# Even products of the transform in fp32 on tables split by row parity, with sums and differences taken in the banks

### What is the reference?

```python
def reference(x, moe_w_gate, moe_w_val, moe_w_out, moe2_w_in, moe2_w_out):
    X = np.fft.fft(x, axis=1)                    # x: (2, 3008, 256), over the rows
    x = np.fft.fft(X, axis=2).real.reshape(6016, 256)
    gate = 1.0 / (1.0 + np.exp(-(x @ moe_w_gate)))      # 256 x 1536
    x = (gate * (x @ moe_w_val)) @ moe_w_out            # 1536 x 256
    h = x @ moe2_w_in                                   # 256 x 2048
    return (h * np.cos(h)) @ moe2_w_out                 # 2048 x 256
```

### What was edited?

The rows of an even table are grouped so that, for frequencies n and their mirror images, the even rows' part is added and the odd rows' part enters with its sign turned. The tables `tev` keep half the columns (190 and 188 in place of 378 and 376) and one fp32 copy in place of a high and a low one. Bank EV[u][0] collects one parity of rows for both q, EV[u][1] the other (row tile 1 is cut into two halves of 64 rows). ScalarE copies the first bank to `es`, and VectorE writes sums and differences back to the banks (`mirror`). The high and low parts of the folded even data fall away, and with them `even_x_hi` and `even_x_lo`. The last row's even part is gathered by GpSimd with signs, so that `move_low` and `add_nyq` go. The weight chunks are turned in the groups 0 to 2, 3 and 4, and 5; `xoh` and `xol` get four buffers each; the order of work changes on all engines. The host code builds the new tables and reorders the output.

```diff
-UK = max(FU)
+EH = (FU[1] // 2 + 1, FU[2] // 2)
...
+NX = 4
...
+    TURNED = [banks[i:i + 2] for i in (0, 2, 6, 0, 2, 0)]
+    FREED = {3: 0, 4: 1, 5: 3}
     turns = draw[:, :].rearrange("p (h n) -> p h n", h=HALVES)
     PX, QX, PH, QH = banks[4:8]
     X_OF, H_OF = (PX, QX), (PH, QH)
-    EV = banks[0:4]
+    EV = [[banks[1], banks[0]], [banks[3], banks[2]]]
...
-        for m, (done, count) in enumerate(((x_in[0], 16), (x_in[1], 16), (x_in[0], 32))):
+        for m, (done, count) in enumerate(((x_in[1], 16), (x_in[0], 32), (x_in[1], 32))):
             pool.wait_ge(done, count)
             pool.dma_start(todd[:, m, :, :, :].rearrange("p c s n -> p (c s n)"), todd_in[m]).then_inc(odd_in[m], 16)
+        pool.wait_ge(x_in[0], 48)
         for i in range(2 * M):
-            if i == M:
-                pool.wait_ge(w_done, 8)
-                pool.wait_ge(sums, 4)
-            pool.dma_start(tev[:, i // M, i % M, :, :, :].rearrange("p c s n -> p (c s n)"), tev_in[i]).then_inc(ev_in[i], 16)
-
-        for b in range(B):
-            pool.wait_ge(xe_lo, M * b + M)
-            nc.gpsimd.tensor_copy(xn[:, :, :, :, b].rearrange("k m u p -> k p m u"), xe[:, b, :, :, 2:4, P - 1]).then_inc(nyq_x_cp, 1)
+            pool.dma_start(tev[:, i // M, i % M, :, :].rearrange("p c n -> p (c n)"), tev_in[i]).then_inc(ev_in[i], 16)
...
         def odd_x_hi(i):
             act.wait_ge(seq_s, i + 1)
             act.wait_ge(seq_d, i + 1)
-            if i >= 2:
-                done, count = ((odd_used, 1), (odd_used, 2), (odd_h, 2), (odd_used, 3))[i - 2]
-                act.wait_ge(done, count)
-            nc.scalar.activation(xoh[:, i % 2, :, :, :], gg[:, :, 1:3, :], ACT.Copy).then_inc(xo_hi, 1)
-
-        def even_x_hi(i):
-            act.wait_ge(mid_s, i + 1)
-            act.wait_ge(mid_d, i + 1)
-            nc.scalar.activation(xe[:, i // M, 0, i % M, :, :], ff[:, :, :], ACT.Copy).then_inc(xe_hi, 1)
+            if i >= NX:
+                act.wait_ge(odd_used, i - NX + 1)
+            nc.scalar.activation(xoh[:, i % NX, :, :, :], gg[:, :, 1:3, :], ACT.Copy).then_inc(xo_hi, 1)
...
         def even_hi(b, n):
-            u, q = orders[b][n]
-            act.wait_ge(e_done, 4 * b + n + 1)
+            u, q = n % 2, n // 2
+            act.wait_ge(e_mix, 8 * b + (2, 4, 7, 8)[n])
             act.wait_ge(w_done, 2 * WCH)
             act.wait_ge(blank, 2)
-            nc.scalar.activation((ph, qh)[q][rows(q), col(b, 1 + u)], EV[2 * u + q][rows(q), 0:FU[1 + u]], ACT.Copy).then_inc(e_hi, 1)
+            nc.scalar.activation((ph, qh)[q][rows(q), col(b, 1 + u)], EV[u][q][rows(q), 0:FU[1 + u]], ACT.Copy).then_inc(e_hi, 1)
+
+        def even_copy(b, u):
+            act.wait_ge(e_half, 2 * b + u + 1)
+            if b:
+                act.wait_ge(e_mix, 8)
+            nc.scalar.activation(es[:, u, 0:2 * EH[u]], EV[u][0][:, 0:2 * EH[u]], ACT.Copy).then_inc(e_cp, 1)
...
         turned_hi(0)
-        turned_hi(1, (0,))
+        turned_hi(1)
+        odd_x_hi(0)
+        turned_hi(2)
         turned_lo(0)
-        turned_hi(1, (1,))
-        odd_x_hi(0)
-        turned_hi(2, (0,))
         turned_lo(1)
-        even_x_hi(0)
-        turned_hi(2, (1,))
+        odd_x_hi(1)
         turned_hi(3, (0,))
         turned_lo(2)
         turned_hi(3, (1,))
-        odd_x_hi(1)
-        even_x_hi(1)
         turned_hi(4, (0,))
+        odd_x_hi(2)
+        turned_hi(4, (1,))
         turned_lo(3)
-        turned_hi(4, (1,))
-        odd_x_hi(2)
+        odd_x_hi(3)
+        turned_lo(4)
         turned_hi(5, (0,))
-        even_x_hi(2)
+        odd_x_hi(4)
         turned_hi(5, (1,))
-        turned_lo(4)
         turned_lo(5)
         copy_h(0)
-        odd_x_hi(3)
-        even_hi(0, 0)
-        even_x_hi(3)
-        even_hi(0, 1)
-        even_lo(0, 0)
+        odd_x_hi(5)
+        even_copy(0, 0)
         odd_hi(0, (0,))
-        even_lo(0, 1)
+        even_copy(0, 1)
         odd_hi(0, (1,))
-        odd_x_hi(4)
-        even_x_hi(4)
-        even_hi(0, 2)
-        even_hi(0, 3)
-        even_lo(0, 2)
-        even_lo(0, 3)
+        for n in range(4):
+            even_hi(0, n)
+        for n in range(4):
+            even_lo(0, n)
 
         def out1_hi(i):
             act.wait_ge(o1_in[i], 16)
             nc.scalar.activation(wo[:, i, 0, :, :], stage1(i), ACT.Copy, scale=SCALE1).then_inc(o1_hi, 1)
 
-        odd_x_hi(5)
-        even_x_hi(5)
-        act.wait_ge(e_done, 4)
-        act.wait_ge(nyq_x_cp, 1)
         out1_hi(0)
-        copy_h(1)
+        for u in range(2):
+            even_copy(1, u)
         even_hi(1, 0)
         even_hi(1, 1)
+        copy_h(1, (0,))
         even_lo(1, 0)
         even_hi(1, 2)
         even_lo(1, 1)
         even_hi(1, 3)
         even_lo(1, 2)
         even_lo(1, 3)
+        copy_h(1, (1,))
...
         def fold_quarter(i):
             dve.wait_ge(seq_s, i + 1)
             dve.wait_ge(seq_d, i + 1)
-            if i:
-                dve.wait_ge(xe_lo, i)
-            quarter = ff[:, :, :].rearrange("p (a s) n -> p a s n", a=2)
+            quarter = xe[:, i // M, i % M, :, :].rearrange("p (a s) n -> p a s n", a=2)
             ends = gg[:, :, 0:4:3, :]
             nc.vector.tensor_tensor(quarter[:, :, 0, :], ends[:, 0, :, :], ends[:, 1, :, :], ALU.add).then_inc(mid_s, 1)
             nc.vector.tensor_tensor(quarter[:, :, 1, :], ends[:, 0, :, :], ends[:, 1, :, :], ALU.subtract).then_inc(mid_d, 1)
 
         def odd_x_lo(i):
             dve.wait_ge(xo_hi, i + 1)
-            nc.vector.tensor_tensor(xol[:, i % 2, :, :, :], gg[:, :, 1:3, :], xoh[:, i % 2, :, :, :].bitcast(F32), ALU.subtract).then_inc(xo_lo, 1)
-
-        def even_x_lo(i):
-            dve.wait_ge(xe_hi, i + 1)
-            nc.vector.tensor_tensor(xe[:, i // M, 1, i % M, :, :], ff[:, :, :], xe[:, i // M, 0, i % M, :, :].bitcast(F32), ALU.subtract).then_inc(xe_lo, 1)
+            nc.vector.tensor_tensor(xol[:, i % NX, :, :, :], gg[:, :, 1:3, :], xoh[:, i % NX, :, :, :].bitcast(F32), ALU.subtract).then_inc(xo_lo, 1)
+
+        def mirror(b):
+            def one(u, q, minus):
+                w = EH[u]
+                if q:
+                    dve.wait_ge(e_mix, 8 * b + ((2, 4), (5, 6))[minus][u])
+                nc.vector.tensor_tensor(EV[u][q][:, minus * w:minus * w + w], es[:, u, q * w:q * w + w], EV[u][1][:, q * w:q * w + w],
+                                        (ALU.add, ALU.subtract)[minus]).then_inc(e_mix, 1)
+
+            for u in range(2):
+                dve.wait_ge(e_cp, 2 * b + u + 1)
+                dve.wait_ge(e_done, 2 * b + u + 1)
+                for minus in range(2):
+                    one(u, 0, minus)
+            for minus in range(2):
+                for u in range(2):
+                    one(u, 1, minus)
...
-        fold_rows(0)
-        fold_cols(0)
-        fold_half(0)
-        fold_quarter(0)
-        odd_x_lo(0)
...
+        for i in range(XT):
+            fold_rows(i)
+            fold_cols(i)
+            fold_half(i)
+            fold_quarter(i)
+            if i < XT - 1:
+                odd_x_lo(i)
+        combine(0)
+        odd_x_lo(5)
+        odd_rest(0, range(2))
+        mirror(0)
+        odd_rest(0, range(2, 4))
         def out1_lo(i):
             dve.wait_ge(o1_hi, i + 1)
             nc.vector.scalar_tensor_tensor(wo[:, i, 1, :, :], stage1(i), SCALE1, wo[:, i, 0, :, :].bitcast(F32), ALU.mult, ALU.subtract).then_inc(o1_lo, 1)
 
-        odd_x_lo(5)
-        even_x_lo(5)
-        odd_rest(0, range(4))
         dve.wait_ge(wn_in, 32)
         nc.vector.tensor_tensor(wn[:, :], wnh[:, :], wnl[:, :], ALU.add).then_inc(wn_sum, 1)
         out1_lo(0)
+        mirror(1)
         combine(1)
...
+                if not b and m == 1:
+                    pe.wait_ge(wt_lo, 6)
                 if b and m == 0:
                     pe.wait_ge(f_out, 2 * q + 2)
                 if b and m == 1:
...
-        def even_part(b, n, ms):
-            u, q = orders[b][n]
-            k = 2 * u + q
-            if ms[0] == 0:
-                if b:
-                    pe.wait_ge(e_lo, k + 1)
-                else:
-                    pe.wait_ge(wt_lo, 2 * WCH - (2, 2, 1, 0)[k])
+        def even_part(b, u, ms):
+            half, w = P // 2, EH[u]
             for m in ms:
-                pe.wait_ge(xe_lo, b * M + m + 1)
+                if m == 0 and b:
+                    pe.wait_ge(e_lo, u + 3)
+                elif m == 0:
+                    pe.wait_ge(wt_lo, (12, 10)[u])
+                pe.wait_ge(mid_s, b * M + m + 1)
+                pe.wait_ge(mid_d, b * M + m + 1)
                 pe.wait_ge(ev_in[u * M + m], 16)
-                slot = (u, 3 - u)[q]
-                for i, (p, s) in enumerate(((0, 0), (0, 1), (1, 0))):
-                    done = nc.tensor.matmul(EV[k][:, 0:FU[1 + u]], xe[:, b, p, m, slot, :], tev[:, u, m, q, s, 0:FU[1 + u]],
-                                            start=m == 0 and i == 0, stop=m == M - 1 and i == 2)
-            if ms[-1] == M - 1:
```

(173 more changed lines are left out.)

### What did one profiled run look like?

How to read it: one execution, slowest core, us unless ns; L and a number is a source line. 1 busy time by engine, 2 the same in 40 slices (tenths; PEclk the granted TensorE clock), 3 DMA queues, 4 the chain that set the end, 5 groups by cost and what they waited for, 6 DMA issues and landing times.

```text
span 951.1 us, 14340 instructions
## 1 busy us (share of the span) xinstructions
PE 944.8 (99%) x4147; PEld 773.3 (81%) x4147; DVE 740.1 (78%) x1152; ACT 591.7 (62%) x1068; POOL 648.7 (68%) x523
## 2 busy tenths in 40 slices
PE   9999999999999999999999999999999999999998
PEld 5788888888888888888888888888888888888886
DVE  5889988888888988998766767676676677667666
ACT  4565545545555454555677677777767767767765
POOL 3037878889888889799476666756656665765552
PEclk9999999999999999999999999999999999999999
DMA  9940211211211300303700200110020011001001
GB/s 374 334 100 1 67 45 45 84 43 44 83 55 32 124 35 22 126 25 123 270 1 1 81 7 1 43 45 1 1 87 1 0 44 44 1 1 44 1 1 44
DMA packets 24273, 59.02 MB, mean 62 GB/s; under 512 B 7822, under 2 KB 14618, under 8 KB 23450
## 3 DMA queue, kind: packets, MB, share of 16 engines
q1 hardware_dynamic: 22636, 51.10, 15.0%
q0 software_dynamic: 1440, 7.02, 1.9%
q10 hardware_dynamic: 144, 0.26, 0.1%
HBM read 38.14 MB, written 20.24 MB: 61 GB/s over the span
## 4 chain that ended last, share of the span: by engine, by line
PE 91%; DVE 1%; issue 0%; ACT 0%; DVEq 0%; ACTq 0%
PE bank L1233 24%; PE bank L1171 20%; PE bank L1253 9%; PE bank L1255 9%; PE bank L1254 9%; PE bank L1206 7%; PE bank L1207 7%; PE bank L1208 7%; DVE gv L971 0%; DVE bank L1009 0%; DVE gl L975 0%; DVE yo L1037 0%; DVE rem L963 0%; ACT sn L685 0%; DVE val L916 0%
## 5 line engine op out<-in xcount | busy, mean ns | idle before, releaser
L435 POOL TENSOR_TENSOR gl<-gv,gh 128x502 fp32r<-128x502 f32 x189 | 241.2, 1287 | 183.8 <-ACT gh L693 183.8
L417 POOL TENSOR_TENSOR al<-act_,ah 128x502 fp32r<-128x502 f32 x144 | 189.5, 1337 | 4.7 <-ACT ah L599 4.7
L971 DVE TENSOR_TENSOR gv<-sn,bank 128x502 f32<-128x502 f32 x192 | 129.7, 676 | 50.7 <-ACT sn L685 48.5
L693 ACT ACTIVATE gh<-gv 128x502 fp32r<-128x502 f32 x192 | 118.4, 617 | 81.1 <-DVE gv L971 80.8
L963 DVE SCALAR_TENSOR_TENSOR rem<-rnd,bank 128x502 f32<-128x502 int32 x192 | 125.4, 673 | 55.6 <-ACT rnd L678 55.1
L599 ACT ACTIVATE ah<-act_ 128x502 fp32r<-128x502 f32 x144 | 89.5, 625 | 107.6 <-PE bank L1208 47.0
L412 POOL TENSOR_TENSOR act_<-gate,val 128x502 f32<-128x502 f32 x72 | 113.5, 1576 | 61.5 <-DVE val L916 57.8
L685 ACT ACTIVATE sn<-rem 128x502 f32<-128x502 f32 x192 | 119.0, 620 | 52.4 <-DVE rem L963 52.4
L1253 PE MATMUL bank<-gh,wo 128*128 128x502 f32 x384 | 150.0, 391 | 0.1
L1255 PE MATMUL bank<-gh,wo 128*128 128x502 f32 x384 | 149.7, 390 | 0.0
L1254 PE MATMUL bank<-gl,wo 128*128 128x502 f32 x384 | 149.5, 389 | 0.0
(11 more groups left out here) (129 smaller groups left out, 1718.3 us busy)
## 6 DMA issues: line engine op xcount, KB each, us to landing
xin<-xq SPq DMA_DIRECT2D x6, 1032.0 KB, 8.5
x_d<-xr SPq DMA_DIRECT2D x6, 1004.0 KB, 3.8
xr<-x_d SPq DMA_DIRECT2D x6, 1004.0 KB, 5.0
out<-yo SPq DMA_DIRECT2D x10, 502.0 KB, 2.8
tev<-tev_d POOLq DMA_DIRECT2D x6, 756.0 KB, 11.1
wo_d<-wot SPq DMA_DIRECT2D x8, 512.0 KB, 2.6
wo<-wo_d SPq DMA_DIRECT2D x8, 512.0 KB, 4.6
w_d<-w2t SPq DMA_DIRECT2D x4, 896.0 KB, 4.7
```

The lines of the kernel that those rows point to most:

```text
L417: nc.gpsimd.tensor_tensor(al[:, f % 2, s, :], act_[:, s, :], ah[:, f % 2, s, :].bitcast(F32), ALU.subtract).then_inc(a_lo, 1)
L435: nc.gpsimd.tensor_tensor(gl[:, e, :], gv[:, e, :], gh[:, e, :].bitcast(F32), ALU.subtract).then_inc(g_lo, 1)
L971: nc.vector.tensor_tensor(gv[:, e, :], sn[:, e % 2, :], bank_of(q, (C11, C12, C22, CHAIN)[e]), ALU.mult).then_inc(gvs, 1)
```

### How fast was the old version?

| what | value |
|---|---|
| device time, median of 3 | 952.93 us (952.62 to 953.49) |
| profiled execution: its own time, its span | 952.9 us, 951.1 us |
| PE (TensorE matmul) busy | 944.8 us, 99% |
| DVE (VectorE) busy | 740.1 us, 78% |
| ACT (ScalarE) busy | 591.7 us, 62% |
| POOL (GpSimd) busy | 648.7 us, 68% |
| granted TensorE clock | full speed in every slice |
| chain of waits that ended last | PE 91% |
| 10 to 20, 20 to 30, 30 to 40 us: PE busy, DMA rate | 10.00, 10.00, 9.95 us; 422, 420, 422 GB/s |
| 80 to 90, 90 to 100, 100 to 110 us: DVE busy | 10.00, 10.00, 10.00 us |

### Did it help?

Run time stayed within half a per cent, up by 0.22%.

| | before | after |
|---|---|---|
| device time, median (8 runs each) | 953.39 us | 955.35 us |
| ratio of after to before | | 1.0022, 95% interval 1.0013 to 1.0031 |
| profiled execution: its span | 951.1 us | 953.5 us |
| PE busy, 10 to 50 us | 39.55 us | 37.70 us |
| DVE busy, 10 to 50 us | 33.41 us | 36.38 us |

The change made the kernel slower by 2.0 us (955.35 - 953.39), which is 0.2% and clear of the interval. The two traces part in three places.

The account below looks back on a forecast made before the run. The prediction took VectorE's start of layer one to bound the gain, with most of TensorE's 5.1 us saving lost in waits. It took 1.1 us from 952.9 us to get 951.8 us, range 949.5 to 954.5.

Parts of the forecast that it names:

- Less TensorE work, 5.1 us: TensorE's even products in the transform: 72 matmuls costing 13.1 us become 24 slots of 0.33 us, 8.0 us in all.
- Most of it is lost in waits, about 3 us: Transform: TensorE's saving mostly goes to waits on the first combine and each batch's serial copy, mirror and low parts.
- VectorE decides what reaches the end: Start of layer one: VectorE's first tile, at 58.18 us before, and not TensorE's saving sets the gain.
- The last low part comes near 57 us: End of the transform: the second batch's last even low part was expected near 57 us.
- starts near 58 again: VectorE's first tile of layer one, with combine's second half awaiting a ScalarE copy placed last: start near 58 us.
- VectorE's idle 0.56 us between its first tiles and some tenths of its start come back, 1.1 us: VectorE at layer one's start: regained idle time plus a slightly earlier start, the whole 1.1 us gain counted on.
- The way to the other side, 955.5 us: Strongest slower case: sixth chunk's late high part and serial mirror start layer one 3 us later; slower by over 0.2%: 0.15.

### Why was the prediction wrong?

The prediction said 951.8 us, range 949.5 to 954.5, with faster by over 0.2% at 0.37 and slower at 0.15. Measured were 955.35 us beside 953.39: slower by 0.2% where a gain was forecast.

**Main cause.** On ScalarE the change puts one copy behind the last two low parts of the transform. That copy of a bank feeds the second half of combine, VectorE's sums and differences of the second batch's odd products, and combine precedes layer one on VectorE. VectorE's first tile of layer one then starts at 60.81 us in place of 58.18, and VectorE is the engine that holds TensorE in the first chunk: TensorE's longest wait there grew from 0.39 to 1.18 us. With this one copy moved ahead of the two low parts the changed kernel took 953.37 us (ratio to before 1.0003, interval 0.9994 to 1.0012); with the copy moved behind them the kernel before took 955.42 us (1.0022, 1.0013 to 1.0031), just what the change took. The rest of the change, as it stands, made no difference outside that interval of 0.1% either way.

**Step by step.**
- *Less TensorE work, 5.1 us: 24 slots of 0.33 us, each one fp32 matmul or a pair of halves on 64 rows.* Right in kind, too large: the even products went from 13.1 to 9.25 us, 3.9 us less. The halves do run side by side, and within a run of one shape a slot took 0.32 us, as scaled down from 512 columns. Left out were the changes between matmuls on 128 rows and on 64, about 0.2 us each, eight in all, which bring the mean slot to 0.385 us.
- *Most of it is lost in waits, about 3 us: for the first combine, which frees the odd banks, and for the serial mirror of each batch.* Right in the sum, not in every part. TensorE began layer one at 57.04 us, before at 57.10. The mirrored sums cost it 1.8 us in the first batch and 0.4 in the second. The first combine ended at 43.0 us, not near 41, but TensorE reached that point only at 42.2 and no wait for it is recorded. In its place came 1.3 us for the sixth weight chunk's second high part. VectorE had work from 9.59 to 47.6 us without a wait: with that high part moved earlier on ScalarE the kernel took 955.36 us, and TensorE's wait of 1.11 us for it became two of 0.67 and 0.61.
- *VectorE decides what reaches the end.* Right: in both kernels the end went with the start of VectorE's first tile (in the changed kernel 60.81 us, and 59.47 with the copy earlier, which is 58.9 once that execution's 0.54 us later start of combine is taken off; in the kernel before 58.18 us, and 60.69 with the copy last), while TensorE began layer one between 56.8 and 57.6 us in all four.
- *"The last low part comes near 57 us", and with the copy behind it VectorE "starts near 58 again".* This is the step that failed. The low part ended at 59.42 us, the copy behind it at 59.80, and the first tile started at 60.81. The copy's place was seen, but the two low parts before it were timed as if ScalarE ran through them. Each waits for a subtraction that TensorE does between its groups of layer one, at 57.72 and 58.57 us, so ScalarE stood idle for 0.53 and 0.36 us with the copy's bank complete since about 57.2. The kernel before already showed this: its last low part, held up by the same subtractions, ended at 59.57 us.
- *VectorE's idle 0.56 us between its first tiles and some tenths of its start come back, 1.1 us.* The idle time did come back, the start did not: in the changed kernel its first tiles run without the 0.56 us wait. It went to cover a part of the 2.63 us late start instead of becoming a gain; two VectorE operations that now met GpSimd ones, or met them for longer, took 0.49 and 0.37 us more, and TensorE's group at 73.30 us came at 75.38, 2.08 later.
- *The way to the other side, 955.5 us.* Its time was met by luck, for its reason was not: it named the sixth chunk's high part and the serial mirror, which would start layer one 3 us later. TensorE did not start layer one late (57.04 us); VectorE did, for the place of a copy.

**What stays open.** How much of the 3.9 us could be had was not tried: with the copy early the kernel equals the one before, and VectorE still holds TensorE once in the first chunk, for 0.66 us. VectorE's first tile then still starts later than before (58.9 us against 58.18), as the second batch's mirror and combine now follow each other on VectorE; that this is what keeps the gain away is argued, not shown. The fp32 products on half the columns, the smaller tables and the grouping of the weight turns were not run one by one.

### What carries over to other kernels?

Where stages meet, look for the engine that leads in the next stage, and time its first instruction through every queue that feeds it, in program order; an instruction whose input is ready may stand behind one that waits for a third engine. Here that was worth 2 us, the whole of what was measured, and the trace of the kernel before already had the waits in it. Work taken from an engine that is busy 99% of the time gives time back only if what it waits for next comes earlier too.

### What did the runs show of the hardware?

A VectorE operation that reads two operands from SBUF took longer when it met a GpSimd one, and ended a fixed time after that one's end. The next two fences are DVE and POOL timelines after; the two after them are DVE and POOL with the copy moved early:

```profile
68.10 1.44 DVE L834 SCALAR_TENSOR_TENSOR wo<-stage,wo 128x768 fp32r<-128x768 f32 x1
73.70 1.04 DVE L815 TENSOR_TENSOR pl<-fbuf,ph 128x376 fp32r<-128x376 f32 x1
99.26 0.95 DVE L834 SCALAR_TENSOR_TENSOR wo<-stage,wo 128x768 fp32r<-128x768 f32 x1
```

```profile
66.22 2.50 POOL L415 TENSOR_TENSOR al<-act_,ah 128x502 fp32r<-128x502 f32 x2
71.82 2.51 POOL L415 TENSOR_TENSOR al<-act_,ah 128x502 fp32r<-128x502 f32 x2
```

```profile
67.00 1.22 DVE L834 SCALAR_TENSOR_TENSOR wo<-stage,wo 128x768 fp32r<-128x768 f32 x1
72.49 0.94 DVE L815 TENSOR_TENSOR pl<-fbuf,ph 128x376 fp32r<-128x376 f32 x1
```

```profile
64.89 2.52 POOL L415 TENSOR_TENSOR al<-act_,ah 128x502 fp32r<-128x502 f32 x2
70.49 2.53 POOL L415 TENSOR_TENSOR al<-act_,ah 128x502 fp32r<-128x502 f32 x2
```

The operation on `wo` took 0.95 us with GpSimd idle, and 1.44 and 1.22 us when it met one. In those two cases it ended at 69.54 and 68.22 us, 0.82 and 0.81 us after the GpSimd operations' ends at 68.72 and 67.41; the one on `pl` ended 0.41 us after them both times (74.74 - 74.33, 73.43 - 73.02). The VectorE sums that read one operand from a bank kept their 0.67 us (`val` at 73.11, beside GpSimd's 71.82 to 74.33). Where VectorE came first, GpSimd was the one that followed: its product `act_` began at 70.27 and 101.28 us and ended at 71.86 and 102.56, 1.14 and 1.16 us after VectorE's own product, which kept its 0.67 and 0.68 us, had ended at 70.72 and 101.40. The Trainium skill says, in "SBUF — State Buffer", section "Who interferes with whom", that VectorE's second pair of ports is GpSimd's only one and that the conflict is an exclusive lock. The trace agrees: the end follows the other's end, whatever the overlap was.

The pairs of fp32 matmuls on 64 rows each started together (38.34 us both) and took one slot, as the fp32r ones of the odd products did (27.92 us both). A change between 128 and 64 rows cost about 0.2 us: two starts in a row came 0.26 us apart in place of 0.16.
